# SoLU rows of the token stage turned by VectorE and a DRAM round trip, with the down product two tiles behind

### Which function is being tuned?

```python
a = softmax(p @ k.T * scale) @ v                    # 64 heads, 576 keys packed into 32
x = softmax(q @ a.T * scale) @ a                    # 4608 x 512
h = x @ w_in                                        # 4608 x 1024
solu = h * softmax(h)
ln = (solu - mean(solu)) / sqrt(var(solu) + 1e-6) * g_ln
x = ln @ w_out                                      # 4608 x 512
e = argmax(x @ w_gate)                              # one of 8 experts for each token
out = gate * (relu(x @ w1[e]) @ w2[e])
```

### What does the change do?

For tiles 2 to 35 the TensorE transposes are replaced: VectorE transposes `hbuf` in blocks of 32x32 (`z_turn`), SyncE's queue stores the blocks to DRAM and loads them back with block rows and columns exchanged (`z_store`, `z_load`), and ScalarE and VectorE read the high and low part from SBUF instead of PSUM. The down product runs two tiles behind, and ranks and scatters three; tiles 2 and 3 do one half of tile 1's down product each. The matmuls with the low part of z come last in the down product. The first expert's eight pieces of weights are loaded one or two per tile, its rows later into a buffer of their own, and the order at the end of the token stage is rewritten.

```diff
-LEAD = 24
+LEAD = 22
...
+    z_dram = nc.dram_tensor("z_blocks", [2, P, F], F32, kind="Internal").ap()
...
+        x_first = sb("x_first", [P, NB, PC], F32, at=raw_at + 4 * CH * 4)
...
-        aTm_at = offset[0]
-        aTm = sb("aTm", [P, 2, 4, P], F32R)
-        aTr_at = offset[0]
-        aTr = sb("aTr", [P, 2, 2, P], F32R)
+        z_in_at = offset[0]
+        z_in = sb("z_in", [P, 4, KF, 32], F32)
+        z_in_end = offset[0]
+        aT = sb("aT", [P, 2, 2, P + 64], F32R)
...
+        zt = sb("zt", [P, 4, KF, 32], F32, at=x_raw_at)
...
+        def z_tile(t):
+            return 1 if t == 2 else t - 2 if t > 3 else None
+        def y_tile(t):
+            return t - 2 if t > 2 else None
+        def a_part(t, part):
+            rows = aT[:, part, :, :].rearrange("p j (g c) -> p j g c", g=3)
+            return rows[:, :, 0:3:2, :] if batch_of(t) is None else rows[:, :, 0:2, :]
+        def row_tile(t):
+            return t - 3 if t > 2 else None
...
+            def z_store(t):
+                sp.wait_ge(z_blocks_turned, t - 1)
+                wait(sp, z_loaded, 64 * (t - 3))
+                sp.dma_start(z_dram[t % 2], zt[:].rearrange("p j k t -> p (j k t)")).then_inc(z_stored, 16)
+            def z_load(t):
+                sp.wait_ge(z_stored, 16 * (t - 1))
+                sp.wait_ge(z_lo_done, t)
+                if t == 2:
+                    sp.wait_ge(gate_lo_done, 1)
+                    sp.wait_ge(numbers_cast, 14)
+                for j in range(4):
+                    of = z_dram[t % 2][:, 2 * P * j:2 * P * (j + 1)]
+                    sp.dma_start(z_in[32 * j:32 * j + 32, :, :, :].rearrange("f q k t -> f q (k t)"),
+                                 of.rearrange("(q f) c -> f q c", q=4)).then_inc(z_loaded, 16)
             for t in range(NT):
                 if there(t + 2):
                     load_q(t + 2)
+                if t > 2:
+                    z_load(t - 1)
+                if t >= 2:
+                    z_store(t)
                 u = unit_at(t)
                 if u is not None and u + 2 < UNITS:
                     load_unit(u + 2)
-                if t == LEAD + 2:
+                if t == LAST - 1:
                     sp.wait_ge(packed_raw, UNITS)
                     sp.wait_ge(lead_known, 2)
                     e = sp.value_load(lead_i[0:1, 0:1], min_val=0, max_val=E - 1)
-                    for n in range(NCH):
+                for n in range(NCH):
+                    if t == max(n, 1) + LAST - 2:
                         sp.dma_start(raw_e[:, n, :],
                                      w_exp[bass.ds(e, 1), :, n * CH:(n + 1) * CH].rearrange("o p c -> p (o c)")
-                                     ).then_inc(first_raw_in, 16)
+                                     ).then_inc(first_raw_in[n], 16)
+            z_load(NT - 1)
...
-                wait(po, logits_exp, t - 1)
-                nc.gpsimd.tensor_tensor(small[:, 10 + q:11 + q], small[:, 8 + q:9 + q], r,
+                wait(po, y_done, t - 2)
+                wait(po, logits_exp, t - 2)
+                nc.gpsimd.tensor_tensor(small[:, 18 + t % 3:19 + t % 3], small[:, 8 + q:9 + q], r,
...
+                po.wait_ge(first_lo_done, 6)
                 row = po.value_load(lead_i[0:1, 1:2], min_val=0, max_val=(E - 1) * CAP)
                 passed(44, x_let)
-                load_x(row)
+                load_x(row, x_first)
...
-            po.wait_ge(numbers_cast, 14)
-            other_batch()
             for t in range(2, NT):
-                if there(t - 1):
-                    factor(t - 1)
+                r = row_tile(t)
+                factor(t - 1)
+                if (t + 1) % TPP == MIXED:
+                    other_batch(t + 1)
                 if there(t + 1):
                     probs(t + 1)
-                if there(t - 2):
-                    place(t - 2)
-                    scatter_y(t - 2)
+                if r is not None:
+                    place(r)
+                    scatter_y(r)
+                if t == LAST + 6:
+                    first_x()
                 if 0 <= t - LAST < NCH:
                     first_lo(t - LAST)
...
-                if t == LAST + 2:
-                    first_x()
...
-                if batch_of(t) is None:
-                    act.wait_ge(blanks_set, 3)
-                    wait(act, hidden_done, t - TPP + 1)
-                    for b in range(2):
-                        mm = nc.scalar.activation(aTm[:, 0, 2 * b:2 * b + 2, 64 * b:64 * b + 64],
-                                                  a_ps.rearrange("p (j c) -> p j c", j=2)[:, :, 64 * b:64 * b + 64],
-                                                  ACT.Copy)
-                    mm.then_inc(a_hi_done, 1)
-                else:
-                    wait(act, hidden_done, t)
-                    nc.scalar.activation(aTr[:, 0, :, :], a_ps.rearrange("p (j c) -> p j c", j=2),
-                                         ACT.Copy).then_inc(a_hi_done, 1)
+                wait(act, hidden_done, t)
+                nc.scalar.activation(a_part(t, 0), a_ps.rearrange("p (j g c) -> p j g c", j=2, g=2),
+                                     ACT.Copy).then_inc(a_hi_done, 1)
             def exp_h(t):
                 q = t % 2
                 act.wait_ge(minus_max, t + 1)
-                wait(act, z_turned, t)
+                wait(act, z_turned, min(t, 2))
+                wait(act, z_blocks_turned, t - 2)
                 wait(act, squares_summed, t)
...
             def z_hi(t):
-                act.wait_ge(z_turned, t + 1)
                 wait(act, y_product, t)
                 if t == 0:
                     act.wait_ge(mean_done, 1)
-                nc.scalar.activation(zr[:, 0, :].rearrange("p (a b) -> p a b", a=2), t_ps, ACT.Copy).then_inc(z_hi_done, 1)
+                if t < 2:
+                    act.wait_ge(z_turned, t + 1)
+                    nc.scalar.activation(zr[:, 0, :].rearrange("p (a b) -> p a b", a=2), t_ps, ACT.Copy).then_inc(z_hi_done, 1)
+                else:
+                    act.wait_ge(z_loaded, 64 * (t - 1))
+                    nc.scalar.activation(zr[:, 0, :].rearrange("p (k q t) -> p k q t", k=KF, q=4),
+                                         z_in[:].rearrange("p q k t -> p k q t"), ACT.Copy).then_inc(z_hi_done, 1)
...
-            z_hi(NT - 1)
-            exp_l(NT - 2)
+            z_hi(NT - 2)
+            exp_l(NT - 3)
             act.wait_ge(squares_summed, NT)
             nc.scalar.activation(small[:, 47:48], half_c[:], ACT.Copy).then_inc(expert_hi_done, NCH)
             act.wait_ge(first_lo_done, NCH)
+            act.wait_ge(meta_kept, 1)
             e_h_hi(0, 0)
             e_h_hi(0, 1)
+            z_hi(NT - 1)
+            copy_y(NT - 2)
+            exp_l(NT - 2)
+            e_h_hi(0, 2)
+            e_h_hi(0, 3)
             copy_y(NT - 1)
             exp_l(NT - 1)
-            for c in range(2, KF):
+            for c in range(4, KF):
...
+            def z_turn(t):
+                dve.wait_ge(solu_done, t + 1)
+                wait(dve, z_stored, 16 * (t - 2))
+                nc.vector.transpose(zt[:], hbuf[:].rearrange("p (k j f) -> p j k f", k=KF, j=4)).then_inc(z_blocks_turned, 1)
             def z_lo(t):
+                dve.wait_ge(z_hi_done, t + 1)
+                nc.vector.tensor_tensor(zr[:, 1, :].rearrange("p (k q t) -> p k q t", k=KF, q=4),
+                                        z_in[:].rearrange("p q k t -> p k q t"),
+                                        zr[:, 0, :].bitcast(F32).rearrange("p (k q t) -> p k q t", k=KF, q=4),
+                                        ALU.subtract).then_inc(z_lo_done, 1)
+            def first_z_lo(t):
...
+                    z_lo(t - 2)
                     max_s(t + 1)
                 else:
                     if there(t + 1):
                         max_s(t + 1)
-                    z_lo(t - 1)
+                    if t == 2:
+                        first_z_lo(1)
+                    elif t > 3:
+                        z_lo(t - 2)
                     if v is not None:
                         k_lo(v)
-                    pick(t - 2)
+                    if r is not None:
+                        pick(r)
...
+                z_turn(t)
+                if y_tile(t) is not None:
+                    take_logits(y_tile(t))
...
-            DOWN = [(a, b, k) for a, b in ((0, 0), (1, 0), (0, 1)) for k in range(KF)]
+            FIRST_DOWN = [(a, b, k) for a, b in ((0, 0), (1, 0), (0, 1)) for k in range(KF)]
+            DOWN = [(a, b, k) for a, b in ((0, 0), (0, 1), (1, 0)) for k in range(KF)]
...
-                    if n == KF:
+                    if a == 1 and k == 0:
                         pe.wait_ge(z_lo_done, t + 1)
...
+            def down(t, first, last):
+                if t < 4:
+                    y_down(1, first, last, t - 2)
+                else:
+                    y_down(t - 2, first, last)
...
-                y_down(t - 1, 0, 4)
-                if there(t - 2):
```

(139 more changed lines are left out.)

31 lines of the change are left out of this document (8 added, 23 removed).

### What did one profiled run look like?

One profiled execution on the slowest core, in us unless ns is written; L12 is line 12 of the kernel. 1 busy time (PEld: TensorE's weight loads), 2 busy tenths in 40 slices (PEclk: granted clock), 3 DMA queues, 4 the chain that ended last, 5 costly groups with the idle time before them and its releaser, 6 DMA issues.

```text
span 939.9 us, 20021 instructions
## 1 busy us (share of the span) xinstructions
PE 913.5 (97%) x6748; PEld 846.6 (90%) x6749; DVE 532.2 (57%) x1409; ACT 422.8 (45%) x901; POOL 394.8 (42%) x701
## 2 busy tenths in 40 slices
PE   5979999999999999999999999999999999999998
PEld 3658888889889898898999999999999999999995
DVE  2665667766667666675566663364555554333731
ACT  3644555555455554555556232253433444222521
POOL 4242232223223232234655254455555656554552
PEclk9979999999999999999999999999999999999999
DMA  8602203233331331143210161153444435111111
GB/s 345 206 12 80 96 32 100 91 102 102 95 98 36 101 108 29 47 179 92 72 35 35 50 230 49 47 154 116 137 134 140 140 114 165 52 37 39 42 48 37
DMA packets 66543, 89.89 MB, mean 96 GB/s; under 512 B 45168, under 2 KB 48432, under 8 KB 66480
## 3 DMA queue, kind: packets, MB, share of 16 engines
q1 hardware_dynamic: 54736, 59.86, 20.1%
q0 software_dynamic: 11744, 29.22, 10.2%
HBM read 70.02 MB, written 19.02 MB: 95 GB/s over the span
## 4 chain that ended last, share of the span: by engine, by line
PE 85%; issue 6%; POOL 5%; ACT 1%; DMA 1%; DVE 1%; SPq 0%; POOLq 0%; ACTq 0%; DVEq 0%
PE ps L1856 22%; PE ps L1879 20%; PE ps L1806 17%; PE ps L1769 6%; PE ps L1705 3%; PE ps L1778 3%; PE ps L1698 2%; PE ps L1740 2%; PE ps L1678 2%; PE ps L1653 2%; POOL W L595 2%; PE ps L1895 1%; PE ps L1662 1%; PE ps L1612 1%; POOL y_sorted L589 1%
## 5 line engine op out<-in xcount | busy, mean ns | idle before, releaser
L1806 PE MATMUL ps<-w_out,zr 128*128 128x264 f32 (+1 forms) x1728 | 231.9, 287 | 0.0
L1806 PEld LDWEIGHTS ps<-w_out,zr 128*128 128x128 f32 x1728 | 217.4, 189 | 14.3 <-issue 11.4
L1856 PE MATMUL ps<-xr,W 128*128 128x288 f32 x1536 | 207.8, 296 | 0.0
L1856 PEld LDWEIGHTS ps<-xr,W 128*128 128x128 f32 x1536 | 205.5, 189 | 0.0
L1879 PE MATMUL ps<-hT,W 128*128 128x288 f32 x1440 | 194.3, 295 | 0.0
L1879 PEld LDWEIGHTS ps<-hT,W 128*128 128x128 f32 x1440 | 192.8, 188 | 0.0
L624 POOL DMA_INDIRECT out<-yb,idx_s x135 | 138.3, 1024 | 35.6 <-issue 31.3
L1362 DVE SCALAR_TENSOR_TENSOR hT<-ps,hT 128x288 fp32r<-128x288 f32 x128 | 57.2, 455 | 113.6 <-ACT hT L935 113.3
L546 POOL TENSOR_TENSOR sbuf<-sbuf,msum 128x256 f32<-128x256 f32 x36 | 22.2, 616 | 222.2 <-DVE msum L1135 222.2
L942 ACT ACTIVATE yb<-yt,gate_s 128x128 f32<-128x128 f32 x135 | 41.2, 390 | 156.7 <-DVE yt L1369 156.7
L935 ACT ACTIVATE hT<-ps 128x288 fp32r<-128x288 f32 x128 | 50.6, 408 | 89.4 <-PE ps L1856 89.1
(11 more groups left out here) (253 smaller groups left out, 1343.9 us busy)
## 6 DMA issues: line engine op xcount, KB each, us to landing
raw_x<-w_exp SPq DMA_DIRECT2D x40, 512.0 KB, 4.9
vb<-v_t SPq DMA_DIRECT2D x16, 640.0 KB, 5.3
x_raw<-y_sorted POOLq DMA_DIRECT2D x68, 146.2 KB, 3.3
kb<-k_t SPq DMA_DIRECT2D x16, 576.0 KB, 4.4
qb<-q_t SPq DMA_DIRECT2D x144, 64.0 KB, 2.8
raw_e<-w_exp SPq DMA_DIRECT2D x8, 512.0 KB, 8.1
out<-yb,idx_s POOLq DMA_INDIRECT x135
raw_in<-w_moe SPq DMA_DIRECT2D x4, 512.0 KB, 9.4
```

Source lines behind the costliest of these rows:

```text
L1806: mm = nc.tensor.matmul(ps[:, 4 + c, 0:cols], zr[:, a, k * P:(k + 1) * P], w_out[:, b, k, c, 0:cols], start=(n == 0), stop=(n == 3 * KF - 1))
L1856: mm = nc.tensor.matmul(ps[:, c % UB, 0:TW], W[:, a, k * F + c * P:k * F + (c + 1) * P], xr[:, b, k, :], start=(a + b + k == 0), stop=(b = ...
```

### What were the times without the change?

| | |
|---|---|
| median of 3 runs | 939.93 us (938.64 to 940.41) |
| the profiled execution | 941.55 us |
| its span in the trace | 939.9 us |
| TensorE matmul, busy | 913.5 us (97%) |
| VectorE, busy | 532.2 us (57%) |
| ScalarE, busy | 422.8 us (45%) |
| GpSimd, busy | 394.8 us (42%) |
| DMA | 89.89 MB, 96 GB/s |
| granted clock, mean | 0.993 |

### Did it help?

Slower: a run takes 0.84% more time than it did.

The changed kernel takes 949.14 us (median; 947.28 to 949.77) against 939.93 us before (938.64 to 942.07), five runs each: a ratio of 1.0084, with a 95% interval of 1.0066 to 1.0102. The profiled execution took 947.28 us; its span is 945.7 us, 5.8 us more than before.

What follows compares the result with a forecast made beforehand. The prediction took TensorE to bound the token stage. From 939.9 us it subtracted 30 us for the removed transposes and added 2 us for tiles 2 and 3 and the tail: about 912 us, range 905 to 921.

Steps and rivals of the forecast that it cites:

- 34 x 0.87 = 30 us, TensorE being the limit.: Token stage: taking a group of eight transposes, 0.87 us of full TensorE, out of each of 34 tiles saves 30 us.
- VectorE goes from 69% to some 83% busy, still under TensorE.: Token stage: the added 32x32 transpose, 1.2 us per tile of about 11 us, leaves VectorE less busy than TensorE.
- Logits that VectorE takes a bit later still fit.: Between down products: 3.7 us of scores and up product cover y's copy and high part, about 2 us, despite later logits.
- The low part stays near its 1,218 ns.: Token stage, VectorE: making the low part of z takes about as long as before, 1,218 ns.
- 2 us for tiles 2 and 3 and for the tail.: Tiles 2 and 3 sharing one down product, and tile 35's row coming closer to the second expert tile, cost 2 us.
- The way named to the other side, a round trip that misses its tile (961 us).: DRAM round trip queued behind unit loads: TensorE waits perhaps 1.5 us in 34 tiles, 51 us; chance of slower 0.06.

### Why was the prediction wrong?

The forecast was 912 us, 28 us faster; the kernel came out 9 us slower (949.14 against 939.93 us). The main cause: taking the transposes out of TensorE's queue should have freed about 30 us, and TensorE then idled 27.4 us more (26.4 to 53.8 us in the span), because what stood behind the transposes waits on VectorE and ScalarE, in an order that the change made later still. 14.4 us of the waits went with VectorE's order alone, and 7.0 us with an earlier place for the product of the packed values. At the first expert's down product all that was saved was given back (535.56 against 535.20 us). Behind it 5.4 us were lost, 3.2 of them in one wait of the second expert tile; 4.0 of the 5.4 came back when the last rank was placed earlier.

- **"34 x 0.87 = 30 us, TensorE being the limit."** This step failed. It took the limit before for the limit after. A full TensorE can be full because its work covers the short steps of other engines. It is seen best where a key unit is worked on: the transposes stood between the packed values' product and the scores, which wait for VectorE's scaling of that product (`ppb`). That wait, nowhere before, came to 7.3 us; with the product moved one sixth of the down product earlier it was 0.3 us and the kernel took 942.16 us. A smaller part is the size: the matmuls left were the same, yet TensorE's busy time fell by only 21.6 us. The groups of the down product and the experts took 5.4 us more (234.0, 210.8 and 194.6 us against 231.9, 207.8 and 194.3), part of it at a lower granted clock (0.988 in the mean against 0.993).
- **"VectorE goes from 69% to some 83% busy, still under TensorE."** By the prediction's own figures it is 80%, since 1.2 of 11 us are 11 points. The share came to 78% between 200 and 300 us, and the 32x32 transpose took 1.24 us in the median against 1.21 predicted, so the load was right and the conclusion wrong. A share says nothing of order. On VectorE the transpose stood ahead of the copy of the logits, and the low part of z ahead of the pick of the expert (`hot`). From the logits a chain leads over the copy of y, the high part, the low part and the pick to the rank on TensorE, and the maximum that starts the key unit's exponentials (`eb`) stands behind it; all of it came late. TensorE waited 11.4 us for `hot` and 6.6 us for `eb`. With only these two orders turned, the kernel took 934.83 us and the two waits 3.6 us.
- **"Logits that VectorE takes a bit later still fit."** For the high part of z this held: the down product waited 0.4 us for it in all. The step looked at that reader only; rank and key unit read the same chain.
- **"The low part stays near its 1,218 ns."** It took 1,431 ns in the mean and once 3.80 us, and went back to 1,212 to 1,227 ns once GpSimd's subtractions in the same tiles were cut to 8 columns. This term was mis-sized. What it costs in time is not settled.
- **"2 us for tiles 2 and 3 and for the tail."** Mis-sized. After the first expert down product began, 5.4 us were lost; the last rank stood 3.4 us ahead of it instead of 8.2 (at 532.13 against 526.96 us), the rows of the second tile came late, and its up product waited 3.2 us and then ran slower. With two chunks of the first tile's up product moved behind the rank the kernel took 943.9 us, and the wait was 0.9 us.
- **The way named to the other side, a round trip that misses its tile (961 us).** The direction came out and the mechanism was wrong. The store took 2.8 us, not 4.4, and with every tile stored twice, which made a round trip 1.1 us longer, the kernel took 949.34 us, the same time.

With all three reorderings together (the packed values' product earlier, VectorE's two orders turned, the last rank earlier) the kernel took 925.14 us, 0.9836 of the time before: TensorE was busy 26.2 us less than before the change and idle 7.6 us more (887.3 of 921.3 us). The round trip brings about half of the 30 us once the order around it is right. What the same orders do without the round trip was not tried; the waits that they take away weren't there before the change.

The 13 us between 925 and the forecast of 912 are not all explained. In the trace, whose execution took 922.93 us, 9.4 us are missing: TensorE's work fell by 3.8 us less than 30, and its idling grew by 5.6 us more than the 2 charged. By its group the down product took 235.6 us against 231.9 before the change; why is not shown. The waits that the trace names between 85 and 600 us come to 9.3 us, against 1.7 before the change: 2.6 for GpSimd's probabilities, 1.9 for queries, which share SyncE's queue with the round trip, 1.9 for `hot`, 1.7 for `eb`, 0.9 for the expert's hidden rows and 0.3 without a named cause. The 1.7 us for `eb` are one wait, in tile 3, where the tiles share one down product. ScalarE, which never waited for a load of z in the changed kernel, did so five times here, 2.5 us in all, so the round trip's room is about used up; the down product waited for none of it.

### What carries over to other kernels?

Work that is taken from a full engine is worth its duration only where nothing behind it in the queue waits: for each removed piece, look at what the next instruction waits for and when that was ready. Added work on a half idle engine costs by its place in that engine's order: put what another engine waits for first and the work with a tile of slack last. When a pipeline gets a stage deeper, its end gets longer too, so compare how far the last result stands before its first reader.

### What did the runs show of the hardware?

VectorE's subtraction of 128x1024 took 1.214 to 1.226 us while one input came from PSUM, also beside GpSimd's 2.4 us subtractions. From the kernel before:

```profile
439.79 2.40 POOL L595 TENSOR_TENSOR W<-raw_e,W 128x1024 fp32r<-128x1024 f32 x1 [2.05 <-ACT W L845]
...
441.38 1.23 DVE L1176 TENSOR_TENSOR zr<-ps,zr 128x1024 fp32r<-128x1024 f32 x1
```

With both inputs in SBUF it took 1.85 to 1.88 us in seven of the last tiles, in which GpSimd's subtraction, itself from SBUF to SBUF, was under way when it began, and 3.80 us in one, in which that began 0.3 us behind it. Each time it ended about 1.1 us after GpSimd's:

```profile
484.07 3.80 DVE L1229 TENSOR_TENSOR zr<-z_in,zr 128x1024 fp32r<-128x1024 f32 x1 [0.60 <-ACT zr L864]
...
484.37 2.41 POOL L642 TENSOR_TENSOR W<-raw_e,W 128x1024 fp32r<-128x1024 f32 x1
```

484.07 + 3.80 is 487.87 us, and GpSimd's ended at 486.78 us.

With GpSimd's subtractions cut to 8 columns all 34 took 1.212 to 1.227 us. The Trainium skill, in "SBUF — State Buffer", section "SBUF: two separate sides", says that VectorE and GpSimd share a port pair by an exclusive lock, and that a VectorE operation with two SBUF inputs takes part in it against a GpSimd operation that reads SBUF; the traces agree, in that VectorE's operation ended about 1.1 us after GpSimd's each time, as if held until then, and in that the subtractions with an input from PSUM were spared. It says too that whoever starts first keeps the pair; in the rows of the 3.80 us VectorE's record begins 0.3 us ahead and VectorE was held all the same. The record does not show when either engine asked for the pair.

The same section says that DMA and engine accesses can't slow each other. This agrees with the runs as far as they go: with 512 KB more stored per tile the kernel's time was the same.

The granted clock fell after TensorE had idled. In the changed kernel TensorE waited 2.38 us for a rank and the next 24 matmuls took 4.43 us; 24 of the same form in an undisturbed tile took 3.04 us:

```profile
488.75 0.18 PE L1911 MATMUL ps<-hot,tri 128*128 128x8 bf16 x1 [2.38 <-DVE hot L1262]
...
488.81 4.43 PE L1877 MATMUL ps<-w_out,zr 128*128 128x264 f32 x24
```

Busy time from 480 to 535 us, the clock in the third column from the end:

```profile
480.00:535.00 55.00, 47.52 (x344) 45.49 (x343) 32.18 (x93) 22.09 (x48) 24.11 (x48) 0.94 0.29 94
```

Before, the same window had 54.69 us busy at a clock of 1.00. Of the two levels, 1.2 and 2.4 GHz, the lower one was thus granted for a part of it. That wait cost at least 1.4 us more than its length. Not every wait did: behind the next one, of 1.27 us at 500.68 us, 40 matmuls of the same form took 5.05 us, as they did before (5.04 us).
